# Attention's side work in other slots: x copies on VectorE and the value product in two bursts of three chunks

## What was changed

The statistics of three tiles come one slot later, and the division with them (four slots behind the scores in place of three). The value product of a head is made in two bursts of three chunks, in slots 2 and 5, in place of three bursts of two in slots 1, 3 and 5. VectorE in place of ScalarE copies x out of PSUM in slot 0, and the bits are taken in slot 3 in place of 2. On ScalarE keys are scaled in slot 3 (before in 4) and rounded in slot 1 (before in 2). GpSimd cuts keys in slot 2 (before in 3) and splits x in slots 1 and 5 of a pair (before in 3 and 5).

```diff
--- before.py
+++ after.py
@@ -68,8 +68,8 @@
     ALONE = 1e30
     PENALTY = float(2 ** 40)
     PAIR_ROW = pair_row(BITS)
-    LAG_NORM, LAG_T, LAG_PV, LAG_OUT = GROUP, TILES, 2 * TILES, 3 * TILES
-    BURST = 2
+    LAG_NORM, LAG_T, LAG_PV, LAG_OUT = GROUP + 1, TILES, 2 * TILES, 3 * TILES
+    BURST = 3
     BIT_ROWS = 64
     assert S == 768 and D == 64 and HEADS == 16 and UNITS % SLOTS == 0
 
@@ -389,18 +389,20 @@
             nc.gpsimd.tensor_scalar(w, w, row_inv[:, col:col + 1], row_uniform[:, col:col + 1],
                                     ALU.mult, ALU.add).then_inc(normalised, 1)
 
-        def split_out(pair, s):
+        def split_high(pair):
 
             at_x = (slice(None), bass.ds(pair - 2, 1), slice(None))
-            high = x_high[at_x].rearrange("p a q -> p (a q)")
-            if s == 3:
-                pool.wait_ge(evicted, 4 * pair - 4)
-                gate(2)
-                nc.gpsimd.tensor_copy(high, x_sum[:, :]).then_inc(x_high_ready, 1)
-            if s == 5:
-                pool.wait_ge(x_high_ready, pair - 1)
-                nc.gpsimd.tensor_tensor(x_low[at_x].rearrange("p a q -> p (a q)"), x_sum[:, :], high.bitcast(F32),
-                                        ALU.subtract).then_inc(x_low_ready, 1)
+            pool.wait_ge(evicted, 4 * pair - 4)
+            gate(2)
+            nc.gpsimd.tensor_copy(x_high[at_x].rearrange("p a q -> p (a q)"), x_sum[:, :]).then_inc(x_high_ready, 1)
+
+        def split_low(pair):
+
+            at_x = (slice(None), bass.ds(pair - 2, 1), slice(None))
+            pool.wait_ge(x_high_ready, pair - 1)
+            nc.gpsimd.tensor_tensor(x_low[at_x].rearrange("p a q -> p (a q)"), x_sum[:, :],
+                                    x_high[at_x].rearrange("p a q -> p (a q)").bitcast(F32),
+                                    ALU.subtract).then_inc(x_low_ready, 1)
 
         def slots(pair, begun, last):
             for s in range(SLOTS):
@@ -409,12 +411,17 @@
                 more = not (last and n == 1)
                 if i == 0 and more:
                     cut_queries(h + 1, 1 - n)
-                if i == 3 and more:
+                if begun >= 2 and s == 2:
+                    pool.wait_ge(x_high_ready, pair - 1)
+                    gate(2)
+                if i == 2 and more:
                     cut_keys(h + 1, 1 - n, SLOTS * pair + (s - LAG_NORM) if begun or n else None)
+                if begun >= 2 and s == TILES - 1:
+                    split_low(pair)
                 if begun or s >= LAG_NORM:
                     normalise(pair, s, not begun and s == LAG_NORM)
-                if begun >= 2:
-                    split_out(pair, s)
+                if begun >= 2 and s == 1:
+                    split_high(pair)
 
         pool.wait_ge(pool_consts, 1)
         pool.wait_ge(q_low, 1)
@@ -527,15 +534,12 @@
                 if bringing:
                     bring_first(pair, s, 2 * begun)
                 exponentials(pair, s, bringing)
-                if i == TILES - 2 and not last:
+                if i == GROUP and not last:
                     scale_keys(pair + 1, n)
                 if i == TILES - 1 and not last:
                     round_queries(pair + 1, n)
-                if i == 2 and not (last and n == 1):
+                if i == 1 and not (last and n == 1):
                     round_keys(2 * pair + n + 1, 1 - n)
-                if i == 0 and SLOTS * begun + s >= LAG_OUT:
-                    for j in two:
-                        evict(pair, s, j, begun)
 
         act.wait_ge(warm_ready, 1)
         nc.scalar.activation(warm[:, 1:2], warm[:, 0:1], ACT.Exp)
@@ -661,20 +665,31 @@
 
         def statistics(pair, s):
 
-            done = (s - GROUP) % SLOTS
+            done = (s - LAG_NORM) % SLOTS
             cols = slice(done, done + GROUP)
             count = (SLOTS // GROUP) * pair + s // GROUP
-            dve.wait_ge(max_ready, SLOTS * pair + s)
+            dve.wait_ge(max_ready, SLOTS * pair + s - 1)
             nc.vector.tensor_scalar(row_alone[:, cols], minus_max[:, cols], MASKED, ALONE,
                                     ALU.is_ge, ALU.mult).then_inc(stats_parts, 1)
             nc.vector.tensor_scalar(row_uniform[:, cols], minus_max[:, cols], MASKED, 1.0 / S,
                                     ALU.is_ge, ALU.mult).then_inc(stats_parts, 1)
-            dve.wait_ge(exp_done, SLOTS * pair + s)
+            dve.wait_ge(exp_done, SLOTS * pair + s - 1)
             dve.wait_ge(stats_parts, 3 * count - 1)
             nc.vector.scalar_tensor_tensor(row_sum_eps[:, cols], row_sum[:, cols], 1e-9,
                                            row_alone[:, cols], ALU.add, ALU.add).then_inc(stats_parts, 1)
             dve.wait_ge(stats_parts, 3 * count)
             nc.vector.reciprocal(row_inv[:, cols], row_sum_eps[:, cols]).then_inc(stats_ready, 1)
+
+        def evict(pair, s, j, begun):
+
+            head = s // TILES - LAG_OUT // TILES
+            own, held_in = (slice(m * D, m * D + D) for m in (head % 2, j))
+            if j == 0:
+                dve.wait_ge(attended, 2 * pair + (head + 1))
+                if begun >= 2 or head + 2 * begun >= 2:
+                    dve.wait_ge(x_low_ready, pair + (1 if head % 2 == 0 else 0))
+            nc.vector.tensor_copy(x_sum[own, j * HALF:(j + 1) * HALF],
+                                  bank[held_in, 6 + head % 2, 0:HALF]).then_inc(evicted, 1)
 
         def maximum(pair, s):
             i = s % TILES
@@ -690,9 +705,12 @@
                 maximum(pair, s)
                 if begun or s >= LAG_T:
                     bring_second(pair, s, 2 * begun)
-                if s % GROUP == 0 and (begun or s):
+                if i == 0 and SLOTS * begun + s >= LAG_OUT:
+                    for j in two:
+                        evict(pair, s, j, begun)
+                if s % GROUP == 1 and (begun or s > 1):
                     statistics(pair, s)
-                if i == 2 and more:
+                if i == 3 and more:
                     take_bits(h + 1, 1 - n)
 
         dve.wait_ge(k_high, 1)
@@ -711,7 +729,7 @@
         slots(PAIRS - 1, 2, True)
         for s in range(LAG_T):
             if s == 0:
-                statistics(PAIRS, s)
+                statistics(PAIRS, 1)
             bring_second(PAIRS, s, 4)
 
         dve.wait_ge(copied_first, UNITS)
```

## The computation

```python
# attention: 2 batches x 8 heads, 768 rows, head size 64, 6 hash bits
q_bits = (einsum('bhsd,dk->bhsk', q, proj) > 0)      # k_bits alike
mask   = bucket(q_bits)[:, :, :, None] == bucket(k_bits)[:, :, None, :]
scores = where(mask, (q @ k.T) / sqrt(64), -1e9)
scores = scores - max(scores, axis=-1)
attn   = exp(scores); attn = attn / (sum(attn, axis=-1) + 1e-9)
x      = (attn @ v), heads side by side                          # 1536 x 512
h      = maximum(maximum(x @ w1, x @ w2), x @ w3)                # 512 -> 768
y      = h @ w_out                                               # 768 -> 512
z      = y @ w_in                                                # 512 -> 2048
g      = where(z >= 1, z, where(z <= -1, 0, (z + 1) ** 2 / 4))
out    = g @ w_out2                                              # 2048 -> 512
```

## The kernel as it stood

| what | before |
|---|---|
| median of 3 runs | 729.1 us (728.87 to 730.17) |
| the profiled execution's own time | 729.24 us |
| its span | 727.4 us |
| busy over the span | TensorE 97%, VectorE 54%, ScalarE 45%, GpSimd 56% |
| busy from 140 to 160 us (attention) | TensorE 19.75, VectorE 16.80, ScalarE 16.39, GpSimd 15.91 us of 20 |
| granted clock of TensorE there | 1.00 of full speed |

### Its profile

The page is one execution under the profiler, slowest core; times in us unless marked ns, Lnnn a source line. Parts: engine busy times, 40 slices in busy tenths (PEclk is TensorE's granted clock), DMA queues, the critical chain, the costliest instruction groups (busy, mean ns, idle before and its releaser), DMA issues.

```text
span 727.4 us, 12342 instructions
## 1 busy us (share of the span) xinstructions
PE 706.6 (97%) x3924; PEld 607.5 (84%) x3924; DVE 395.0 (54%) x663; ACT 324.3 (45%) x634; POOL 406.5 (56%) x471
## 2 busy tenths in 40 slices
PE   6899999999999999999999999999999999999997
PEld 4666666666666599999999999989999999999996
DVE  4887888888787434432354444443352245444443
ACT  4678778787887421111243333331111134333332
POOL 4767878878777822524565455454351465554541
PEclk9899999999999999999999999999999999999999
DMA  7324433443332112011231111314101222111202
GB/s 230 85 85 137 118 92 98 137 117 91 98 101 100 55 44 86 22 43 51 73 88 58 58 58 58 130 50 139 72 22 43 64 58 87 58 58 63 81 15 87
DMA packets 25115, 58.33 MB, mean 80 GB/s; under 512 B 3476, under 2 KB 5524, under 8 KB 25096
## 3 DMA queue, kind: packets, MB, share of 16 engines
q1 hardware_dynamic: 23368, 54.94, 25.1%
q10 hardware_dynamic: 1728, 3.15, 1.2%
HBM read 51.43 MB, written 3.15 MB: 75 GB/s over the span
## 4 chain that ended last, share of the span: by engine, by line
PE 80%; DVE 13%; issue 4%; ACT 1%; DMA 1%; SPq 1%; DVEq 0%
PE bank L891 22%; PE bank L890 21%; PE bank L889 21%; PE bank L828 6%; PE bank L814 4%; DVE minus_max L682 4%; DVE pt L659 3%; DVE row_alone L668 3%; PE bank L845 3%; PE bank L848 2%; DVE k_mask L649 2%; PE bank L801 1%; DMA k_raw<-k_t 1%; ACT weights L507 1%; DVE row_sum_eps L674 0%
## 5 line engine op out<-in xcount | busy, mean ns | idle before, releaser
L346 POOL TENSOR_TENSOR gate_cell<-identity 1x1 f32<-1x1 f32 x151 | 29.8, 197 | 262.3 <-PE bank L891 240.4
L682 DVE TENSOR_REDUCE minus_max<-bank 128x1 f32<-128x768 f32 x96 | 91.3, 952 | 36.8 <-PE bank L848 36.3
L439 POOL TENSOR_TENSOR ring_low<-ring_raw,ring_high 128x512 fp32r<-128x512 f32 (+2 forms) x52 | 105.8, 2035 | 4.3
L507 ACT ACTIVATE weights<-bank,minus_max 128x768 f32<-128x768 f32 x96 | 86.5, 901 | 37.3 <-DVE minus_max L682 34.4
L889 PE MATMUL bank<-x_high,ring_high 128*128 x288 | 96.4, 335 | 0.0
L890 PE MATMUL bank<-x_low,ring_high 128*128 x288 | 96.3, 334 | 0.0
L891 PE MATMUL bank<-x_high,ring_low 128*128 x288 | 96.3, 334 | 0.0
L389 POOL TENSOR_SCALAR weights<-weights,row_inv,row_uniform 128x768 f32<-128x768 f32 x96 | 92.9, 973 | 0.0
L814 PE MATMUL bank<-identity,weights 128*128 128x128 f32 x576 | 84.4, 278 | 7.7 <-DVE pt L659 6.0
L891 PE MATMUL bank<-y_high,ring_low 128*128 128x384 f32 x256 | 86.8, 339 | 0.0
L890 PE MATMUL bank<-y_low,ring_high 128*128 128x384 f32 x256 | 86.7, 339 | 0.0
(11 more groups left out here) (91 smaller groups left out, 1352.2 us busy)
## 6 DMA issues: line engine op xcount, KB each, us to landing
ring_raw<-w_up SPq DMA_DIRECT2D x12, 768.0 KB, 4.4
ring_raw<-w_in SPq DMA_DIRECT2D x32, 256.0 KB, 2.7
out_raw<-w_out SPq DMA_DIRECT2D x32, 256.0 KB, 2.6
q_raw<-q_t SPq DMA_DIRECT2D x16, 384.0 KB, 5.0
k_raw<-k_t SPq DMA_DIRECT2D x16, 384.0 KB, 5.8
both_raw<-q_t SPq DMA_DIRECT2D x16, 192.0 KB, 3.2
both_raw<-k_t SPq DMA_DIRECT2D x16, 192.0 KB, 3.4
v_raw<-v_r SPq DMA_DIRECT2D x16, 192.0 KB, 2.4
```

Source lines behind the costliest of these rows:

```text
L439: nc.gpsimd.tensor_tensor(ring_low[n][:, 0:cols], ring_raw[n][:, 0:cols], ring_high[n][:, 0:cols].bitcast(F32), ALU.subtract).then_inc(rin ...
L507: nc.scalar.activation(weights[:, i, :].rearrange("p (j k) -> p j k", j=2), bank[:, 2 * (i % 2):2 * (i % 2) + 2, 0:HALF], ACT.Exp, bias=mi ...
L682: nc.vector.tensor_reduce(minus_max[:, s:s + 1], bank[:, 2 * (i % 2):2 * (i % 2) + 2, 0:HALF], AX.XY, ALU.max, negate=True).then_inc(max_r ...
```

## Forecast, written ahead of the run

TensorE was taken to set attention's pace, with little slack. Per head 1.7 us of new stalls less 0.4, 0.2 and about 0.3 gave 0.8 us, over 13 heads about +10 us: forecast 738 us, range 725 to 746.

## Measured

The edit cost 1.7% of the run time.

The changed kernel takes 742.25 us (median; 741.57 to 742.97) against 729.11 us: ratio 1.0172, 95% interval 1.0152 to 1.0192, so it is 13.1 us slower. Its profiled execution took 741.57 us and spans 739.8 us. All of the loss lies in attention: the first product of the dense stages starts at 266.99 us in place of 254.68 us, 12.31 us later, and the two spans differ by 12.4 us.

A forecast was written before the change was run, and what follows sets the result against it.

The forecast's parts named there:

- TensorE sets the pace, with little slack: In attention TensorE is busy about 19.4 of every 20 us, yet VectorE and ScalarE must empty its buffers one or two slots later.
- One burst turn per head is saved, 0.2 us: On TensorE, turning to a burst costs 0.20 us; the change removes one such turn per head.
- The stall behind slot 3: VectorE's work after slot 3's scores ends about 5.1 us after slot start; slot 5's second transposes stall near 1.2 us.
- The x copies hold the bit matmuls: After slot 0 VectorE's two x copies, about 1.0 us, hold slot 1's bit matmuls and cost some 0.5 us.
- The statistics leave the cuts of GpSimd: Moved away from GpSimd's cuts, the statistics' first VectorE instruction, 0.99 us for three columns, should mostly vanish.
- The old stalls that could come back: Transposes on TensorE waiting for VectorE's copies, 4.6 us over some 12 heads, should mostly vanish: 0.4 us per head.
- the way to 717 us: Freed 0.8 us per statistics lets VectorE run ahead, no stall forms, 0.4 + 0.2 + 0.3 us per head return; faster: chance 0.2.
- Copies of x off ScalarE: The relief of ScalarE in attention was said to lie off the path; no size was given.
- The sum: Per head in attention: 1.7 us new, less 0.4, 0.2 and about 0.3: 0.8 us; over 13 heads about +10 us.
- 0.3 of overlap: About 0.3 us per head subtracted from the new attention stalls as overlap.

## Review

### Why the prediction was right, and which terms were mis-sized

A head is six slots, 0 to 5, one for each 128 query rows, and the bit matmuls are the small products that give the next head's hash bits. The main cause of the loss is the value product in bursts of three chunks (slots 2 and 5): it leaves two slots of 1.38 us back to back, and the side work that falls into them holds TensorE. With bursts of three put alone into the kernel before, the time was 742.35 us (13.3 us more than before), and with bursts of two put back into the changed kernel it was 728.52 us (13.7 us less than the changed one's 742.25). That most of the loss needs VectorE's side work in those slots was shown by cutting its x copies and bit instructions from 384 to 8 columns, which leaves most of the bits and of x out, with every instruction and wait in place: 729.16 us. In the trace a pair of heads went from 31.42 to 29.70 us by that cut, so 1.72 of the 2.23 us came back that the change had added to a pair (29.19 before).

The forecast was slower, 738.0 us, with a range of 725 to 746; measured were 742.25 us. The direction and the kind of cause were right. That the sum came out near is in part luck, since several of its terms were wrong and offset each other. Step by step:

- **TensorE sets the pace, with little slack.** Right. Its work stayed the same (706.6 us busy before, 706.8 after, 3924 matmuls in both), and the span grew by its stalls: its busy time in attention, from 60 to 230 us, fell from 164.97 to 155.63 us.
- **One burst turn per head is saved, 0.2 us.** Wrong. In the kernel before the bit matmuls stood directly behind a burst and needed no turn of their own (they added 0.65 us to their slot). In the changed kernel they stand alone and add 1.00 us even where nothing holds them, as the run with VectorE's side work cut short showed (a slot of 2.38 us in place of 1.38). That takes back 0.35 of the 0.40 us that the two larger bursts save: a head without stalls takes 13.80 us after 13.85.
- **The stall behind slot 3.** It was priced at 1.2 us, from a chain on VectorE of maximum, copy, two bit instructions, maximum and copy ending 5.1 us after the slot began. In the second head of each pair the chain ended 5.06 us after it, and slots 4 and 5 took 0.37 + 0.90 = 1.27 us too long. The size fits, but VectorE's chain accounts for less than half of it: with its side work cut short 0.79 us stayed, 0.37 in slot 4 and 0.42 in slot 5. Both are then waits for ScalarE, which the prediction had called off the path: the scores of slot 5 start at 118.57 us, behind the exponential of slot 3 that ends at 118.51, and the transposes of slot 5 wait for a copy that stands behind a key scaling of 0.83 us. With the bursts alone, where keys are still scaled in slot 4, these transposes start 0.81 us after their slot, here 1.20; but other side work differs between the two, and a kernel with only the key scaling put back was not tried. In the first head GpSimd got there first: it rounds x and cuts the keys between the first and the second of three divisions, and the transposes of slot 4 wait 0.99 us for it. It did not change the sum: with that rounding put back into its old slot the time was 742.41 us, and the first head had the second head's stall.
- **The x copies hold the bit matmuls.** Right, and near in size: priced at about 0.5 us per head, the wait cost 0.70 us in the first head of a pair and 0.57 in the second, and it went with the copies cut short. Taking the bit matmuls out of its way did not help: moved behind the burst of slot 2 the kernel took 747.94 us, since the transposes of slot 2 then waited for VectorE or GpSimd.
- **The statistics leave the cuts of GpSimd.** Right: their first instruction fell from 989 to 164 ns. The old stalls that could come back were priced at 0.4 us per head, and were larger: a head took 14.60 us on average and would take 13.85 without stalls, 0.75 us less. But VectorE's time was not what was short; it sat idle for 39.8 us ahead of the maxima in 170 us, and 25.6 before. That fits the failure of the way to 717 us, by which freed time lets VectorE run ahead: the next maximum needs scores that TensorE makes only after its burst, and VectorE waited 2.15 us for them in the head read closely.
- **Copies of x off ScalarE.** The prediction called it off the path. With bursts of three that was wrong: put back on ScalarE, the kernel took 747.68 us, 5.4 us more, as the bit matmuls waited still longer.
- **The sum.** Per head 1.7 us of new stalls were expected, less 0.4 for old stalls, 0.2 for the turn and 0.3 of overlap: 0.8 us. Measured stalls are 0.70 + 1.18 + 0.09 us in the first head (slots 1, 4 and 5) and 0.57 + 0.37 + 0.90 in the second, about 1.91 us per head, less 0.75 of old stalls and 0.05 of turns: 1.11 us. So the new stalls were too small by 0.2, the old ones by 0.35, the turn was too large by 0.15, and the 0.3 of overlap had no row behind it and did not show. Twelve heads from bits to bits grew by 13.8 us and the end of attention by 3.2, while the start, up to the bits at 37.36 us (before 42.10), was 4.7 us shorter, in all 12.3 us. Of these 4.7 us 1.3 are only the mark: a first burst stood ahead of the bits before (40.76 to 42.10 us) and stands behind them now, and so counts to the end. Some of the rest is the clock: from 20 to 30 us the granted clock of TensorE was 0.66 in the profile before and 1.00 in the one after. Two runs of the kernel before with a mean granted clock of 1.000 took 728.02 and 728.12 us, about 0.9 us less than its median of 728.99, so the clock explains a part of the shorter start and none of the loss.

What became of the gain that the moves could have brought: with bursts of two the second head of a pair ran in 13.87 us, without stalls and 0.7 us faster than before, while the first took 15.43 us, with waits of 0.96 and 0.27 us for GpSimd's division. That GpSimd's new order is what costs there is read from that trace and not shown; a kernel with bursts of two and GpSimd's old order was not tried.

### What to carry to other kernels

Average slack is not what side work needs: VectorE was busy 126.64 of 170 us and still held TensorE, because its extra 1.1 to 1.25 us (two x copies, or two bit instructions) fell between two slots of 1.38 us that its regular work (a maximum and a copy, 1.34 us from one start to the next) already filled. Before long matmuls are gathered into fewer bursts to save a turn, look for what else shares that turn: 0.35 of the 0.40 us saved per head here were paid again by the bit matmuls, which had lost their place behind a burst. Then follow every engine that must answer slot by slot through the shortest run of slots, with its side work in place; the long burst afterwards does not repay what was late before it. A wait that the profile names may only be the first of two: taking away the one for GpSimd, or for the shared bank, brought nothing, since the next stood right behind it.

### What the runs showed of the hardware

An instruction of VectorE on 128 x 3 elements took 0.65 to 2.02 us where a two-input subtraction of GpSimd was running, in seven places read closely (112 to 158 us of the kernel before), and ended within 0.04 us of its end: for one, VectorE's instruction from 127.56 to 128.53 us, GpSimd's from 126.69 to 128.50 us.

```profile
126.69 1.81 POOL L366 TENSOR_TENSOR q_main<-q_raw,q_main 64x768 fp32r<-64x768 f32 x1 [1.65 <-ACT q_main L476]
...
127.56 0.97 DVE L668 TENSOR_SCALAR row_alone<-minus_max 128x3 f32<-128x3 f32 x1
```

One slot later, away from the cuts, as the changed kernel has it, the same instruction took 164 ns on average, where it had been 989. The maxima and the copies out of PSUM kept their times (954 and 957, 547 and 548 ns) beside the same work of GpSimd. The Trainium skill, in "GPSIMD Engine Reference", section "Specifications", says that GpSimd's interfaces to SBUF are shared with VectorE and that there is contention with VectorE instructions in a two-port mode or with two SBUF inputs. The 989 against 164 ns agree with contention; no run here shows in which mode this instruction, which reads one tile, ran. What I had not expected is how little the freed time was worth: some 0.8 us for each set of statistics on VectorE, and with bursts of two and all the moves together 0.5 us in the measured time (728.52 against 729.02).

The same four bit matmuls, with 64 columns of weights, added 0.65 us to their slot right behind the value product, which has 64 columns too, and 1.00 us where they stood between transposes and scores with 128 columns.
